# Re-laid ScalarE and VectorE queues ahead of the second token mixing, no filler matmuls inside tiles, no key transposes in a batch's last tile

### What is the reference?

```python
# q, k, v, a_re, a_im: (B=4, H=8, S=768, D=48)
mag = sqrt(a_re**2 + a_im**2); scale = minimum(mag, 0.999) / (mag + 1e-06)
a = (a_re + 1j * a_im) * scale
for t in range(S):                                  # per batch and head
    state = a[t][:, None] * state + outer(k[t], v[t])
    y[t] = q[t] @ state.real
x = y as (B, S, 384)
h = maximum(x^T @ w_tok1, 0) @ w_tok2               # mixes tokens, 768 -> 256 -> 768
u = x + h^T
x2 = u + maximum(u @ w_ch1, 0) @ w_ch2              # 384 -> 1536 -> 384
xn = (x2 - mean) / sqrt(var + 1e-06) * g_ln
out = x2 + maximum(xn @ w2_ch1, 0) @ w2_ch2         # 384 -> 1536 -> 384
```

### Which lines change?

It writes ScalarE's and VectorE's order out by hand up to the second mixing (before: up to tile 7) and changes the order in the stretch that was written out already. It drops the five fillers in each tile of the first batch; the fillers ahead of the first tile become 29, and wait for the first `grown_qk` where they waited for the first hat. In each batch's last tile, `turn_k` and `keep_khat` return without work. `outputs` issues the four heads' masked matmuls first and then the four heads' state matmuls. SyncE's first loads come in another order. Cut from the diff below are the parts of both lists behind the first mixing's split of the hidden part.

```diff
--- before.py
+++ after.py
@@ -562,20 +562,20 @@
 
             load_a(0)
             load_a(1)
-            load_v(0)
             load_v(1)
             load_v(2)
-            load_look(0)
             load_piece(1)
             load_qk(0)
-            load_v(3)
-            load_look(1)
+            load_qk(1)
             load_a(2)
             load_piece(0)
-            load_qk(1)
+            load_look(1)
+            load_look(3)
+            load_look(0)
+            load_v(0)
             load_look(2)
-            load_look(3)
             load_a(3)
+            load_v(3)
             lay_rows(0, 0)
             lay_rows(0, 1)
             lay_rows(1, 0)
@@ -742,17 +743,21 @@
                 square_eps(u)
                 log_eps(u)
 
-            def grow_q(u):
-                unit = Unit(u)
+            def wait_grow(u):
                 act.wait_ge(log_sums_done, u + 1)
                 if u == 1:
                     act.wait_ge(ratio_done, u + 1)
-                if unit.before is not None:
-                    act.wait_ge(grown, unit.before + 1)
+                if Unit(u).before is not None:
+                    act.wait_ge(grown, Unit(u).before + 1)
+
+            def grow_q(u):
+                unit = Unit(u)
+                wait_grow(u)
                 nc.scalar.activation(unit.grow[:, 0, :], unit.eps, ACT.Exp, scale=0.5).then_inc(growths, 1)
 
             def shrink_k(u):
                 unit = Unit(u)
+                wait_grow(u)
                 nc.scalar.activation(unit.grow[:, 1, :], unit.eps, ACT.Exp, scale=-0.5).then_inc(shrinks, 1)
 
@@ -809,7 +814,9 @@
                 decay(Unit(u).first)
 
             def keep_khat(n, part):
-                act.wait_ge(k_turned, 2 * n + part + 1)
+                if ends_batch(n):
+                    return
+                act.wait_ge(k_turned, 2 * links(n) + part + 1)
                 nc.scalar.activation(khat[:, part * HB * D2:(part + 1) * HB * D2], turned[:, 0:HB * D2], ACT.Copy).then_inc(khat_kept, 1)
 
             def keep_x(n, slow):
@@ -841,6 +848,8 @@
             def round_x(n):
                 b, j = divmod(n, NT)
                 act.wait_ge(x_kept, n + 1)
+                if b:
+                    act.wait_ge(hidden_ready, (b - 1) * STEPS + (STEPS if j % 2 else FT))
                 nc.scalar.activation(xs_h[:, j, :], x_tile(b, j), ACT.Copy).then_inc(x_rounded, 1)
 
             def prepare(n, *parts):
@@ -917,142 +926,235 @@
                 keep_khat(1, 0)
                 keep_x(0, slow)
                 round_x(0)
+                square(3)
+                log_re(3)
+                inverse_re(3)
                 inverse_mag(2)
-                square(3)
-                decay(3)
                 square_eps(2)
                 log_eps(2)
-                log_re(3)
                 keep_khat(1, 1)
+                decay(3)
+                keep_x(1, slow)
                 log_abs2(3)
-                inverse_re(3)
-                keep_x(1, slow)
+                round_piece(act, 1)
+                keep_khat(2, 0)
                 round_x(1)
                 grow_q(2)
-                keep_khat(2, 0)
-                shrink_k(2)
-                use_turns()
-                abs_of_turns(2)
-                cosine(2)
+                inverse_mag(3)
                 keep_khat(2, 1)
                 decay(4)
-                round_piece(act, 1)
+                shrink_k(2)
+                abs_of_turns(2)
+                use_turns()
+                cosine(2)
                 sine(2)
+                keep_x(2, slow)
+                round_x(2)
                 keep_khat(3, 0)
-                keep_x(2, slow)
-                decay(5)
-                round_x(2)
                 angle(3)
                 use_logs()
-                inverse_mag(3)
                 log_re(4)
+                keep_khat(3, 1)
                 square_eps(3)
-                keep_khat(3, 1)
+                decay(5)
                 log_eps(3)
                 keep_x(3, slow)
                 round_x(3)
-                use_turns()
+                keep_khat(4, 0)
+                inverse_re(4)
                 round_turns(3)
-                keep_khat(4, 0)
-                use_logs()
+                keep_khat(4, 1)
+                shrink_k(3)
                 grow_q(3)
-                shrink_k(3)
                 square(4)
-                keep_khat(4, 1)
-                inverse_re(4)
+                decay(6)
                 log_abs2(4)
-                decay(6)
                 keep_x(4, slow)
+                inverse_mag(4)
                 round_x(4)
-                inverse_mag(4)
                 square_eps(4)
                 log_eps(4)
-                keep_khat(5, 0)
+                abs_of_turns(3)
                 use_turns()
-                abs_of_turns(3)
                 cosine(3)
                 sine(3)
-                keep_khat(5, 1)
-                round_piece(act, 2)
                 if slow:
                     keep_x(5, slow)
                     round_x(5)
                 else:
                     round_y(5)
                 angle(4)
+                round_tok_hidden(0, 0)
+                round_tok_hidden(0, 1)
                 if not slow:
                     keep_y(5)
-                round_tok_hidden(0, 0)
-                round_tok_hidden(0, 1)
+                use_logs()
+                log_re(5)
                 round_turns(4)
-                use_logs()
+                round_piece(act, 2)
+                inverse_re(5)
                 grow_q(4)
...
+                abs_of_turns(9)
+                square(10)
+                relu_hidden(20)
+                relu_hidden(21)
+                round_x(10)
+                sine(9)
+                cosine(9)
+                use_logs()
+                log_re(10)
+                inverse_re(10)
+                relu_hidden(22)
+                log_abs2(10)
+                inverse_mag(10)
+                square_eps(10)
+                log_eps(10)
+                grow_q(10)
+                round_x(7)
+                keep_x(11, slow)
+                relu_hidden(23)
+                round_x(9)
+                round_x(11)
+                shrink_k(10)
+                use_turns()
+                angle(10)
+                for b in range(1, B):
+                    mix_tokens(b)
+                    for j in range(NT):
                         if b + 1 < B:
                             def step(i):
                                 relu_hidden(b * STEPS + 4 * j + i)
@@ -1082,49 +1184,49 @@
 
             use_logs()
             log_re(0)
+            inverse_re(0)
             square(0)
-            inverse_re(0)
+            square(1)
             log_re(1)
-            square(1)
+            log_abs2(0)
             inverse_re(1)
-            log_abs2(0)
             inverse_mag(0)
             square_eps(0)
             log_eps(0)
+            log_abs2(1)
             use_turns()
             angle(0)
             angle(1)
             use_logs()
+            inverse_mag(1)
+            square_eps(1)
             grow_q(0)
-            log_abs2(1)
-            inverse_mag(1)
             shrink_k(0)
-            square_eps(1)
             log_eps(1)
+            decay(0)
             log_re(2)
+            square(2)
             inverse_re(2)
-            square(2)
+            abs_of_turns(0)
             grow_q(1)
             shrink_k(1)
             use_turns()
-            abs_of_turns(0)
             cosine(0)
-            decay(0)
+            round_piece(act, 0)
             sine(0)
             look(0)
             decay(1)
             abs_of_turns(1)
-            round_piece(act, 0)
+            cosine(1)
             look(1)
-            cosine(1)
             look(2)
-            angle(2)
             keep_khat(0, 0)
             decay(2)
             sine(1)
+            angle(2)
+            keep_khat(0, 1)
             use_logs()
             log_abs2(2)
-            keep_khat(0, 1)
             act.wait_ge(flag_set, 1)
             flagged = act.value_load(flag[0:1, 0:1], min_val=0, max_val=P * 16)
             with act.If(flagged < 1):
@@ -1198,6 +1300,8 @@
 
             def sum_turns(u):
                 unit = Unit(u)
+                if u == 0:
+                    dve.wait_ge(keeps_ready, 6)
                 dve.wait_ge(half_turns, u + 1)
                 if unit.first % NT:
                     dve.wait_ge(turns_offset, carried(u + 1))
@@ -1246,6 +1350,8 @@
                         wait_rows(dve, hats_before(n))
                     if n == 2:
                         dve.wait_ge(looks_done, 2)
+                    if n == NT - 1:
+                        dve.wait_ge(decay_ends, Unit(1).past)
                 j = n - unit.first
                 nc.vector.tensor_tensor(hats_of(n)[:, r, :, 0:2 * P].rearrange("p g (x t) -> p g x t", x=2),
```

(310 more changed lines are left out.)

88 lines of the change are left out of this document (40 added, 48 removed).

### Where does the old version spend its time?

The page is one execution under the profiler, slowest core; times in us unless marked ns, Lnnn a source line. Parts: engine busy times, 40 slices in busy tenths (PEclk is TensorE's granted clock), DMA queues, the critical chain, the costliest instruction groups (busy, mean ns, idle before and its releaser), DMA issues.

```text
span 851.4 us, 16507 instructions
## 1 busy us (share of the span) xinstructions
PE 814.2 (96%) x6906; PEld 796.2 (94%) x6906; DVE 472.1 (55%) x811; ACT 418.6 (49%) x758; POOL 26.5 (3%) x39
## 2 busy tenths in 40 slices
PE   0499999999999999999999999999999999999998
PEld 0398899999999999999999999999999999999998
DVE  7989988877676878667724542442133223312122
ACT  8989988777477766676742422321112111211111
POOL 1011000000010000000000000000000000000000
PEclk9999999999999999999999999999999999999999
DMA  9747543343223324122317100000020001000000
GB/s 352 258 142 228 168 147 102 108 138 113 66 78 111 113 84 140 58 85 67 106 27 250 56 1 1 1 1 28 1 84 1 29 29 56 28 1 28 1 28 29
DMA packets 46701, 71.16 MB, mean 84 GB/s; under 512 B 5024, under 2 KB 38048, under 8 KB 46112
## 3 DMA queue, kind: packets, MB, share of 16 engines
q1 hardware_dynamic: 46624, 70.09, 25.8%
HBM read 42.86 MB, written 8.26 MB: 60 GB/s over the span
## 4 chain that ended last, share of the span: by engine, by line
PE 93%; ACT 3%; DVE 1%; DMA 1%; issue 1%; SPq 0%; DVEq 0%; ACTq 0%
PE bank L380 26%; PE bank L382 25%; PE bank L381 25%; PE bank L1688 5%; PE bank L1706 3%; PE bank L1710 2%; PE bank L1676 2%; PE bank L1668 2%; PE bank L1723 2%; PE bank L1783 1%; PE bank L1856 1%; DMA plain_ch<-in_a_pairs_dram 1%; ACT L685 0%; ACT plain_ch L696 0%; DVE turned_x L1408 0%
## 5 line engine op out<-in xcount | busy, mean ns | idle before, releaser
L855 ACT ACTIVATE hidden<-bank 128x384 fp32r<-128x384 f32 x192 | 94.1, 490 | 343.5 <-PE bank L382 343.5
L1329 DVE SCALAR_TENSOR_TENSOR hidden<-bank,hidden 128x384 fp32r<-128x384 f32 x192 | 106.1, 553 | 255.0 <-ACT hidden L855 255.0
L380 PE MATMUL bank<-ch,hidden 128*128 128x384 f32 x576 | 192.7, 335 | 0.1
L382 PE MATMUL bank<-ch,hidden 128*128 128x384 f32 x576 | 192.7, 335 | 0.0
L381 PE MATMUL bank<-ch,hidden 128*128 128x384 f32 x576 | 192.4, 334 | 0.0
L380 PEld LDWEIGHTS bank<-ch,hidden 128*128 128x128 f32 x576 | 108.1, 188 | 0.9 <-DVE hidden L1329 0.5
L382 PEld LDWEIGHTS bank<-ch,hidden 128*128 128x128 f32 x576 | 108.1, 188 | 0.0
L381 PEld LDWEIGHTS bank<-ch,hidden 128*128 128x128 f32 x576 | 108.1, 188 | 0.0
L380 PE MATMUL bank<-turned_x,ch 128*128 128x384 f32 x288 | 102.4, 356 | 0.3 <-DVE hidden L1329 0.3
L382 PE MATMUL bank<-turned_x,ch 128*128 128x384 f32 x288 | 96.9, 337 | 0.0
L381 PE MATMUL bank<-turned_x,ch 128*128 128x384 f32 x288 | 96.7, 336 | 0.0
(11 more groups left out here) (182 smaller groups left out, 1430.1 us busy)
## 6 DMA issues: line engine op xcount, KB each, us to landing
rows<-hats SPq DMA_DIRECT2D x120, 128.5 KB, 2.5
a_t<-in_a_rows_dram SPq DMA_DIRECT2D x18, 384.0 KB, 4.2
qk_t<-in_qk_rows_dram SPq DMA_DIRECT2D x18, 384.0 KB, 3.9
v_t<-in_v_cols_dram SPq DMA_DIRECT2D x24, 192.0 KB, 3.8
plain_ch<-in_moe_w_ch_dram SPq DMA_DIRECT2D x6, 768.0 KB, 6.2
out_dram<-x_u SPq DMA_DIRECT2D x24, 192.0 KB, 2.0
x_kept_dram<-x_u SPq DMA_DIRECT2D x18, 192.0 KB, 2.8
x_u<-x_kept_dram SPq DMA_DIRECT2D x18, 192.0 KB, 3.0
```

The lines of the kernel that those rows point to most:

```text
L380: nc.tensor.matmul(ps, lhs_h, rhs_h, start=first, stop=False, skip_group_check=True)
L382: return nc.tensor.matmul(ps, lhs_l, rhs_h, start=False, stop=final, skip_group_check=True)
L855: nc.scalar.activation(hid_h[:, m % NHID, :], hid_ps[m % 2][:, 0:HALF], ACT.Relu).then_inc(hidden_rounded, 1)
L1329: nc.vector.scalar_tensor_tensor(out=hid_l[:, m % NHID, :], in0=hid_ps[m % 2][:, 0:HALF], scalar=0.0, in1=hid_h[:, m % NHID, :].bitcast(F3 ...
```

### What were the times without the change?

| | before |
|---|---|
| median of 3 runs | 852.69 us |
| profiled execution, its own time | 853.21 us |
| its span | 851.4 us |
| TensorE matmul busy | 814.2 us, 96% of the span |
| VectorE busy | 472.1 us, 55% |
| ScalarE busy | 418.6 us, 49% |
| GpSimd busy | 26.5 us, 3% |
| granted TensorE clock | 1.0 of full speed |

### Did it help?

About level: a run takes 0.25% less time than it did.

The kernel after takes 850.32 us (median of 20 runs, 847.98 to 853.72) against 852.90 us for the kernel before, measured beside it (20 runs, 851.48 to 853.97). The ratio is 0.9975, 95% interval [0.9966, 0.9984]: 2.6 us, where 6 us were forecast. The profiled execution took 850.02 us, its span is 848.2 us. TensorE matmuls are busy for 804.6 us (95%), VectorE for 468.8 us, ScalarE for 407.4 us. The mean granted clock is 0.998 in that run; over the 20 runs it lies between 0.992 and 1.000, and the eight runs at 0.994 or less have a median of 852.4 us, the twelve others 849.8 us.

A forecast was written before the change was run, and what follows sets the result against it. The prediction took TensorE to bound the kernel behind the first mixing and VectorE to set the pace before it; 4 us there plus 2 us from later batches' key transposes gave 852.7 - 6 = 846.7 us, range 843.0 to 851.0.

The forecast's parts named there:

- forecast at 2 us in the three later batches: In each later batch's last tile, two key transposes of 0.33 us leave a TensorE-bound stretch: 3 x 0.66 = 2 us.
- the 4 us for the stretch ahead of the first mixing: Ahead of the first mixing, 4 us gained of about 12 us of fillers, since VectorE sets the pace.
- VectorE's idle time there, 4.4 us: From 43.3 to 90.5 us VectorE idles 4.4 us; one scan of about 1 us also moves behind the mixing's split.
- the first fillers, which could end 5 us sooner: Ahead of the first tile, 29 fillers start at 28.2 us, done by about 38 us, 5 us before that tile's old start.
- 7 us of fillers inside tiles: In the first batch, five fillers cost about 1.2 us a tile, 7 us in six tiles.
- the strongest way to a slower kernel: First tiles and mixing: late hats idle TensorE without fillers, its clock falls, costing 10 us more, for about 857 us.
- The new order behind the mixing brings nothing: Behind the first mixing, the new order was claimed to gain nothing where TensorE is already full.

### Why the forecast of 6 us came out at 2.6 us

**The main cause.** What the change gained, it gained by leaving out the key transposes of each batch's last tile. With that part alone the kernel took 850.09 us against 852.79 us, ratio 0.9963 [0.9949, 0.9977]; with all of the rest and the transposes put back it took 853.07 us against 852.69 us, ratio 1.0008 [0.9993, 1.0023]. The transposes were forecast at 2 us in the three later batches, by two of 0.33 us each in a batch from TensorE's chain, in a stretch where TensorE was busy for 354.66 of 355 us. That step was right: in the trace of the kernel with that part alone the lead grows by 0.73 to 0.75 us at the last tile of each later batch, 2.2 us in all, and by 0.4 us at that of the first batch. 2.7 us were measured.

**The step that failed** is the 4 us for the stretch ahead of the first mixing. The forecast took VectorE's idle time there, 4.4 us, as the room left, and reasoned that the first fillers, which could end 5 us sooner, and 7 us of fillers inside tiles had been in the way. In place of the 4 us the runs showed nothing measurable, ratio 1.0008 for all of the rest, as above. The room itself was nearly right: with the load of v for tile 5 moved forward, the profiled run of the kernel after began the mixing's second matmuls 3.95 us ahead of the kernel before, where it was 2.14 us without that edit. (These are single executions; 0.4 us of either lead is the first batch's missing transposes, and a lead of 0.5 us stood between two executions ahead of any edit.) What was wrong is what the forecast made of it, in three points.

1. The fillers were not on the path. Without the five fillers a tile the kernel before took 853.09 us, ratio 0.9999 [0.9989, 1.0008], and with them put back the kernel after took 849.90 us, not more than its 850.32 us. With the first fillers alone changed, the first tile started 4.6 us earlier and the second 0.4 us, ratio 1.0007 [0.9997, 1.0018]. TensorE's full busy time before, 31.70 of 31.70 us, hid the waits for ScalarE and VectorE that fillers stood in front of; without those in the tiles it is 28.01 us.
2. A lead at one tile is not a lead at the mixing. The re-laid queues did bring the scores of tile 5 forward by 4.1 us in the profiled run. Then TensorE stood 2.02 us for the load of v of that tile, which SyncE issues behind two weight pieces of 768 KB, and 1 us later ran 3.4 us at a granted clock of 0.50, the lower level of 1.2 GHz. At the mixing the lead was 2.14 us. With v loaded ahead of the pieces the kernel took 848.39 us against 852.79, ratio 0.9941 [0.9927, 0.9955], a median 1.9 us below that of the kernel after, whose interval is [0.9966, 0.9984]; the same edit in the kernel before changed nothing, ratio 0.9995 [0.9987, 1.0004], for there v landed some 1.5 us before it was needed. The forecast looked at the engines' idle time and not at the DMA that a quicker engine would run into. The Trainium skill, "DMA: Bandwidth & Descriptors", section "Queues, rings and completion order", says that each DMA engine consumes its descriptors in ring order. The trace is in line with that: v landed 7.8 us after its issue behind the pieces, where such a load has a median of 4.0 us.
3. The fillers did another job. Eight of them put into the wait for v kept the clock at full speed there: outputs began at 81.90 us instead of 81.80, and the mixing's second matmuls at 86.93 us instead of 88.33. So of the lead lost at this place most went with the clock, and little with the wait itself. The kernel took 849.56 us against 852.79, ratio 0.9964 [0.9950, 0.9978], which is not clear of the kernel after's interval. The forecast named the falling clock as the strongest way to a slower kernel and put it at 10 us. It came, but smaller and not in each run: of the kernel after's 20 runs the eight with a mean clock of 0.994 or less have a median of 852.4 us, the others 849.8. With the key transposes put back, the six runs at 0.996 or more have a median of 851.5 us and the six others 856.2. Read so, the rest of the change gains about 1 us where the clock holds and loses over 3 us where it falls, and the two cancel. This goes by a sorting of the runs after the fact; no run sets the clock by itself. The Trainium skill, "TensorE: Matmul & The Clock Gate", section "HAM oscillation — how this bites in real kernels", tells of a matmul kernel whose waits for DMA, of some 3 to 5 us, let the clock fall again and again. The trace agrees in kind and differs in size: here a wait of 2.02 us had 3.4 us at half clock behind it.

**"The new order behind the mixing brings nothing"** was wrong too. Between the scores of tile 6 and those of tile 9 the lead falls from 2.14 to 0.81 us. The order is the cause: with the old order from the mixing on the lead keeps its level over these tiles. TensorE waits 0.63 us for the rows of tile 8 and 0.18 us for those of tile 9. The chain of waits ahead of tile 8, kernel after:

```profile
122.65 0.52 ACT scratch L782
123.17 0.19 ACT hats L810 x2
123.36 0.41 ACT scratch L719
123.78 1.28 ACT L685
125.08 0.53 ACT scratch L792
125.60 0.51 ACT scratch L787
126.14 0.97 DVE hats L1356
```

The table load of 1.28 us (L685) and a sine stand ahead of the cosine (L787) that the hats (L1356) need. That this table load is what costs the lead is not shown: moving it and the cosines forward brought nothing (848.81 us, against 848.39 us with v's load moved alone), and the lead fell by 1.65 us there. With the old order from the mixing on, the mixing itself waited 2.63 us for its sums, and the kernel took 852.76 us, ratio 1.0008 [0.9994, 1.0022]. So the new front and the old tail do not fit together; the kernel before has the old tail and no such wait. What the cheapest order there is stays open.

Along the profiled run the sum reads: 2.14 us of lead at the mixing, 0.81 us at tile 9, 3.28 us ahead of the second MLP, and most of the last 2.47 us from the three later batches' last tiles.

**What else stays open.** TensorE stood 1.85 us within the scores of tile 5, with no releaser in the profile, in the kernel before without its fillers, and the cause of that wait was not found. More fillers ahead of the first tile (38 in place of 29) did not keep the clock up in each run: 851.13 us, ratio 0.9975 [0.9959, 0.9991], with the clock falling at 44.8 and 61.8 us in its profile.

### What carries over to other kernels?

A filler matmul makes an engine look full; before its time is counted as a gain, ask what TensorE would wait for in its place, and take the pace from the engine behind it. When a stretch is to end earlier, follow each input of its last step, loads in the DMA queue above all, to the time at which it lands: a load that is just in time before is late afterwards. Work taken out of a stretch where an engine is truly full paid in full here, 0.73 us where 0.66 was forecast for a batch, and it was the only term of the sum that came out as counted.

### What did the runs show of the hardware that was not expected?

In the profiles here each fall of the granted clock to 0.50, other than at the kernel's end, came within or soon behind an idle stretch of TensorE of 1.3 to 2.6 us, and the low stretches lasted 3.4 to 13.6 us. Whether a fall came differed between runs of the same kernel, and between waits of one run: in the kernel after's profile the clock held behind the wait of 2.42 us ahead of tile 0 and fell behind that of 2.02 us in tile 5. In the kernel with v's load moved, 10.2 us at half clock in the first tiles left no trace at the mixing: its lead at tile 5 was 1.99 us, but at the mixing it was 3.95 us, no less than the 3.54 us of the kernel with fillers in the wait for v, which ran at full clock all the way there. That VectorE sets the pace there is the likely reason and was not tested.
